# A mixer kernel on one Trainium2 core: first phase in blocks of 512 tokens, attention products on quarters of the array, queries turned by VectorE

## The diff under test

The main stream no longer works on the parts of one batch but on 9 blocks of 512 consecutive tokens of the flattened 4608; block j holds the last 64·j tokens of batch j-1 (`UB`) and the first 512-64·j of batch j (`UA`). A block has 12 `up` and 12 `down`, each of 12 matmuls with 512 columns. The residual's low part moves from VectorE to GpSimd (`add_low`), and x2 is stored once per block in up to two pieces. Hidden activations have two buffers, and `uh`, `ul`, `x2` a ring of two.

`SC` and `PV` take operands on partitions 0-63 or 64-127 and write to partitions 0-63 or 64-127 of two neighbouring banks, so that each matmul is 64x64 on one quarter of the array: 16 matmuls per full tile for each, 8 per short one. The zero padding is gone, and with it the memsets.

Queries of batches 1 to 7 come as 32x32 blocks as the keys do, turned by a second VectorE block transpose; 16 more DMAs per tile replace one, 8 of them issued from ScalarE's queue (after the first three tiles). `TQ` remains in the prologue only. Values come in four DMAs per tile (two for the short one) instead of one.

All loops are unrolled. In the prologue parts of `M` (`MP`) stand between the attention jobs, and warm-ups ahead of `PV.2` and `PT.4` are gone.

```diff
-    SPLIT = [0, S // (2 * P) * P, S]
+    BW = 512
+    NB = B * S // BW
+    def share(kind, b):
+        cut = BW - REM * b
+        return (0, cut, b, REM * b) if kind == "UA" else (cut, S, b + 1, 0)
+    GROUPS = [("up", 0), ("up", 1)]
+    for f in range(KF):
+        GROUPS += [("down", f)] + ([("up", f + 2)] if f + 2 < KF else [])
+    PLAN = {1: "SC.0", 3: "PT.0", 6: "SC.1", 7: "PV.0", 8: "PT.1", 9: "SC.2", 10: "PV.1",
+            11: "PT.2", 12: "SC.3", 13: "PV.2", 14: "PT.3", 15: "SC.4", 16: "PV.3", 17: "PT.4", 18: "PV.4",
+            19: "M.0", 20: "M.1", 21: "UA.0 UA.1", 22: "UA.2 UA.3"}
+    REST = {4: "UB.0 UB.1", 5: "UB.2 UB.3"}
...
                 elif kind == "SC":
                     for g in range(PAIRS):
-                        for a in range(2 if t < KS else 1):
-                            c0 = (2 * g + a) * CHUNK
-                            last = nc.tensor.matmul(bank[:, c0:c0 + CHUNK], q_t[:, t % 2, g, a, :],
-                                                    k_t[:, t % 2, g, a * CHUNK:(a + 1) * CHUNK], start=True, stop=True)
+                        for e in range(2):
+                            for a in range(n // CHUNK):
+                                r, s = slice(e * D, (e + 1) * D), slice(a * CHUNK, (a + 1) * CHUNK)
+                                last = nc.tensor.matmul(two[s, e, g * CHUNK:(g + 1) * CHUNK], qt[r, g, s], kt[r, g, s],
+                                                        start=True, stop=True)
...
                 elif kind == "PV":
-                    for h in range(H):
-                        last = nc.tensor.matmul(bank[0:n, h * D:(h + 1) * D], p_buf(i, t)[0:n, h, 0:n],
-                                                nat_tile(i, "v", t)[:, h, :], start=True, stop=True)
+                    for g in range(PAIRS):
+                        for e in range(2):
+                            for a in range(n // CHUNK):
+                                r, s = slice(e * CHUNK, (e + 1) * CHUNK), slice(a * CHUNK, (a + 1) * CHUNK)
+                                last = nc.tensor.matmul(two[s, e, 256 + g * D:256 + (g + 1) * D], pt[r, g, s],
+                                                        vt[r, g, a, :], start=True, stop=True)
...
+            def token_down(kind, b, c, bank):
+                s0, s1, _, _ = share(kind, b)
...
+                for s in range(KS):
+                    a0, a1 = max(s0, s * P), min(s1, (s + 1) * P)
+                    for x in (xh, xl) if a0 < a1 else ():
+                        turned, rows_ = bank[:, a0 - s0:a1 - s0], ident_r[:, a0 - s * P:a1 - s * P]
+                        if a1 - a0 == P:
+                            nc.tensor.matmul(turned.bitcast(F32R), x[:, s, cs], rows_, is_transpose=True,
+                                             start=False, stop=False)
+                        else:
+                            nc.tensor.matmul(turned, x[:, s, cs], rows_, start=False, stop=False)
...
+            def load_queries(j, step, t, n):
+                for g in (n % 2 * 2, n % 2 * 2 + 1):
+                    nc.scalar.dma_start(*block_of(qn, q_in, b, t, 1, n // 2, g)).then_inc(q_loaded[t], DMA)
...
+            def turn(b, t):
+                before = (b, t - 1) if t > 0 else (b - 1, KS)
+                dve.wait_ge(side_full, number[("SC",) + before])
+                for buf, dst, loaded, ready in ((kn, k_t, k_loaded, k_t_ready), (qn, q_t, q_loaded, q_t_ready)):
+                    dve.wait_ge(loaded[t], b * (4 * PAIRS * DMA))
+                    nc.vector.transpose(dst[:, :, 0:rows(t)].bitcast(U32),
+                                        blocks(buf, b, t).bitcast(U32).rearrange("p (g s) -> p g s", g=PAIRS)
+                                        ).then_inc(ready, 1)
...
-            with pe.Fori(0, B - 1) as i:
-                body(i, SIDE, False)
-            body(B - 1, LAST_SIDE, True)
+            for j in range(NB):
+                for g, (kind, f) in enumerate(GROUPS):
+                    if kind == "up":
+                        up(j, f)
+                    else:
+                        down(j, f)
+                    for job in behind(j, g):
+                        side_job(job)
```

More of the change, by code:

```diff
@@ L101, in build @@
[L101 to L122, removed]
@@ new lines, in build @@
+    for n, (kind, t) in enumerate(turn_of):
+        a, c = ((0, 1), (4, 5), (6, 7))[n % 3]
+        if kind == "Q":
+            BANKS["TQ", 0, t], BANKS["TK", 0, t] = (a,), (c,)
+        elif kind == "UA":
+            BANKS["UA", 0, t], BANKS["UA", 0, t + 1] = (a,), (c,)
+        else:
+            BANKS[kind, 0, t] = (a,) if kind == "PT" else (a, c)
+    BANKS["M", 0, 0], BANKS["M", 0, 1] = (2,), (3,)
+    for job in SEQ[len(PRO):]:
+        one = {"TQ": 1, "PT": 0}.get(job[0], job[2] % 2)
+        BANKS[job] = (0, 1) if job[0] in ("SC", "PV") else (one,)
@@ L129, in build, with tile_no @@
+    number = {job: n + 1 for n, job in enumerate(SEQ)}
+    parts = {}
+    for job in SEQ:
+        if job[0] in TWO_PART:
+            parts[job] = len(parts) + 1
+    in_bank = {n: [job for job in SEQ if n in BANKS[job]] for n in range(8)}
+    def tile_no(b, t):
+        return b * NT + t
     with ExitStack() as ctx:
@@ L352, in build @@
         NSP = 4 * KC
+        NP = B // 2
         X2_AT = NJ - 17
@@ L518, in store_out @@
                                      out_tile[bb * REM:(bb + 1) * REM, n % 2, :]).then_inc(s, DMA)
-            def pair(j, last):
-                if not last:
+            for j in range(NP):
+                if j < NP - 1:
                     sp.wait_ge(full, j * NJ + job_no(("U", NU - 1)))
@@ L764, in pair @@
                         o_out(j, m)
[L765 removed]
+                    if j < NP - 1 and X2_AT <= n < X2_AT + X2_PIECES:
                         split_x2(j + 1, n - X2_AT)
[L768 to L774 removed]
         @block.vector
         def _(dve):
[L779 removed]
@@ new lines, in _ @@
+            for j in range(NB):
+                if j > 0:
+                    residual(j - 1)
+                for g, (kind, f) in enumerate(GROUPS):
+                    if kind == "up":
+                        hidden(j, f)
+                    if j == 0 and g == 1:
+                        turn(1, 0)
+                    for job in behind(j, g - 1) if g > 0 else []:
+                        if job[0] == "SC":
+                            softmax_norm(job[1], job[2])
+                    for job in behind(j, g):
+                        if job[0] == "SC":
+                            softmax_shift(job[1], job[2])
+                            n = later(job[1], job[2]) + 1
+                            if n < (B - 1) * NT:
+                                turn(1 + n // NT, n % NT)
+                        elif job[0] in TWO_PART:
+                            side_job(job)
@@ L1008, in gate_low @@
                 r.then_inc(g_lo, 1)
-            def pair(j, last):
-                gates = [m for kind, m in PHASE2 if kind == "SP"]
+            dve.wait_ge(bias_loaded, DMA)
+            for j in range(NP):
                 for n in range(NJ):
@@ new lines, in side_job @@
+            def side_job(job):
+                kind, b, t = job
+                for n in BANKS[job]:
+                    place_ = in_bank[n].index(job)
+                    if place_ > 0:
+                        pe.wait_ge(*emptied(in_bank[n][place_ - 1]))
+                bank = banks[BANKS[job][0]]
+                n = rows(t) if kind in ("TQ", "TK", "SC", "PT", "PV", "WT") else P
+                if kind in ("TQ", "TK"):
+                    pe.wait_ge((q_first if kind == "TQ" else k_first)[t], DMA)
+                    src = nat["q" if kind == "TQ" else "k"][0:n, t, :]
```

904 lines of the change are left out of this document (430 added, 474 removed), and 6 rows, old and new, of the table SIDE.

## The program it belongs to

```python
scores = q_c @ k_c^T / 8        # per chunk of 64 tokens and head
attn   = exp(scores - max); attn /= sum + 1e-9
x      = attn @ v_c             # -> [8, 576, 512]
h      = relu(x^T @ w_tok1) @ w_tok2      # 576 -> 256 -> 576, over tokens
u      = x + h^T
x2     = u + relu(u @ w_ch1) @ w_ch2      # 512 -> 1536 -> 512, over channels
h      = relu(x2 @ w_in); a, g = halves of h
out    = (a * (w_spatial @ layernorm(g) + b_spatial)) @ w_out
```

## The kernel as it stood

| | |
|---|---|
| median of 3 runs | 1360.96 us (1359.4 to 1361.09) |
| profiled execution | 1359.22 us, span 1357.4 us |
| TensorE matmul busy | 1343.2 us, 9485 records |
| VectorE, ScalarE, GpSimd busy | 528.3, 418.6, 64.2 us |
| DMA | 70.57 MB in 183429 packets, mean 52 GB/s |
| granted TensorE clock | full in all slices |

### One profiled run, no edit

One profiled execution on the slowest core, in us unless ns is written; L12 is line 12 of the kernel. 1 busy time (PEld: TensorE's weight loads), 2 busy tenths in 40 slices (PEclk: granted clock), 3 DMA queues, 4 the chain that ended last, 5 costly groups with the idle time before them and its releaser, 6 DMA issues.

```text
span 1357.4 us, 26091 instructions
## 1 busy us (share of the span) xinstructions
PE 1343.2 (99%) x9485; PEld 1291.7 (95%) x9485; DVE 528.3 (39%) x1167; ACT 418.6 (31%) x843; POOL 64.2 (5%) x45
## 2 busy tenths in 40 slices
PE   9999999999999999999999999999999999999998
PEld 9999999999999999999999999999998998998997
DVE  3343234234224324423432342234563463463461
ACT  6532133123213312321321331123433433433332
POOL 3800000000000000000000000122000000000000
PEclk9999999999999999999999999999999999999999
DMA  9523021212302211220230210312021021021002
GB/s 251 127 53 67 21 42 42 40 38 40 66 22 44 54 26 43 55 45 25 53 67 21 42 34 1 130 47 90 1 87 55 0 76 63 0 70 70 1 1 70
DMA packets 183429, 70.57 MB, mean 52 GB/s; under 512 B 159184, under 2 KB 171088, under 8 KB 183312
## 3 DMA queue, kind: packets, MB, share of 16 engines
q1 hardware_dynamic: 183312, 68.98, 20.2%
HBM read 50.05 MB, written 18.87 MB: 51 GB/s over the span
## 4 chain that ended last, share of the span: by engine, by line
PE 99%; issue 1%; ACT 0%; POOL 0%; POOLq 0%
PE bank L1053 31%; PE bank L1206 23%; PE bank L1188 23%; PE bank L1131 5%; PE bank L1115 5%; PE bank L1071 4%; PE bank L1144 3%; PE bank L1106 1%; PE bank L1079 1%; PE bank L1122 1%; PE bank L1225 1%; PE bank L1149 0%; PE bank L1148 0%; PE bank L1082 0%; PE bank L1165 0%
## 5 line engine op out<-in xcount | busy, mean ns | idle before, releaser
L832 DVE SCALAR_TENSOR_TENSOR hidl<-bank,hidh 128x256 fp32r<-128x256 f32 (+1 forms) x192 | 88.0, 458 | 438.6 <-ACT hidh L649 438.6
L1206 PE MATMUL bank<-hidh,w2h 128*128 128x256 f32 (+1 forms) x768 | 237.1, 309 | 0.0
L1188 PE MATMUL bank<-uh,w1h 128*128 128x256 f32 (+1 forms) x768 | 228.3, 297 | 7.8 <-issue 7.8
L1188 PE MATMUL bank<-uh,w1l 128*128 128x256 f32 (+1 forms) x768 | 227.3, 296 | 0.0
L1188 PE MATMUL bank<-ul,w1h 128*128 128x256 f32 (+1 forms) x768 | 227.3, 296 | 0.0
L1206 PE MATMUL bank<-hidh,w2l 128*128 128x256 f32 (+1 forms) x768 | 227.1, 296 | 0.0
L1206 PE MATMUL bank<-hidl,w2h 128*128 128x256 f32 (+1 forms) x768 | 226.7, 295 | 0.0
L649 ACT ACTIVATE hidh<-bank 128x256 fp32r<-128x256 f32 (+1 forms) x192 | 78.9, 411 | 456.6 <-PE bank L1188 456.6
L1188 PEld LDWEIGHTS bank<-uh,w1h 128*128 128x128 f32 x768 | 145.8, 190 | 9.9 <-issue 9.3
L1206 PEld LDWEIGHTS bank<-hidh,w2h 128*128 128x128 f32 x768 | 145.4, 189 | 1.6
L1206 PEld LDWEIGHTS bank<-hidl,w2h 128*128 128x128 f32 x768 | 145.6, 190 | 0.5
(11 more groups left out here) (158 smaller groups left out, 2356.7 us busy)
## 6 DMA issues: line engine op xcount, KB each, us to landing
x2l_raw<-x_scratch SPq DMA_DIRECT2D x32, 256.0 KB, 4.3
out<-out_tile SPq DMA_DIRECT2D x32, 256.0 KB, 2.0
qn<-in_q SPq DMA_DIRECT2D x30, 256.0 KB, 3.2
vn<-in_v SPq DMA_DIRECT2D x30, 256.0 KB, 3.9
kn<-in_k SPq DMA_DIRECT2D x448, 16.0 KB, 1.7
x_scratch<-x_half SPq DMA_DIRECT2D x8, 640.0 KB, 4.2
x_scratch<-x_half SPq DMA_DIRECT2D x8, 512.0 KB, 3.3
w1l_raw<-in_moe_w_ch SPq DMA_DIRECT2D x6, 512.0 KB, 9.1
```

The costliest lines, as they stand in the source:

```text
L832: return nc.vector.scalar_tensor_tensor(lo, src, 0.0, hi.bitcast(F32), op0=ALU.max, op1=ALU.subtract)
L1188: last = nc.tensor.matmul(hid_bank[g % 2][:, 0:width(h)], w, x, start=(c == 0 and e == 0), stop=(c == KC - 1 and e == 2))
L1206: last = nc.tensor.matmul(acc_bank[c][:, 0:n], w, x, start=(f == 0 and e == 0), stop=(f == KF - 1 and e == len(ops) - 1))
```

## A guess before measuring

TensorE's stream was taken as the bound, so its costs were summed record by record: terms of -72.7 us on the profiled 1359.2 gave 1286.5, with 1.7 us for the median 1288. The range was 1254 to 1357 us.

## Measured

Change in run time: -1.1%.

The changed kernel took 1345.65 us (median of 4 runs, 1341.46 to 1347.09), the kernel before 1360.66 on the same chip: a ratio of 0.9886, 95% interval 0.9863 to 0.9909. So 15 us came off where 73 were forecast. The direction was right and the time lies in the range, but by rival 5's road, not by the forecast's. The profiled execution of after took 1341.46 us, the shortest of its four; the others took 1345.5 to 1347.1.

What follows compares the result with a forecast made beforehand.

Steps and rivals of the forecast that it cites:

- rival 5: Queries or values come late, so TensorE waits once per tile: 1.5 us x 40 tiles, 1348 us; chance 0.05.
- records that don't overlap: Rival on `SC` and `PV`: quarters don't overlap, 0.058 us a record, +29.9 us instead of -37.1, 1355 us; chance 0.26.
- DMA issues: Loads issued by SyncE and ScalarE stay hidden, priced at nothing; if cover fails, a late tile costs 1 to 2 us.
- Prologue: Start to first `up`, expected near 46 us: part of the quarters' gain is lost there, +1 us (-3 to +5).
- Block edges: An allowance of +2 us in the sum for `SC.0` and the edges of blocks.
- Quarters: `SC` and `PV` on array quarters: overlap with starts in order, 0.029 us a record, -37.1 us; forecast's chance 0.42.
- rival 2: Overlap of four quarters at once in `SC` and `PV`, 0.0145 us a record, 1254 us; chance 0.12.
- Blocks of 512: Up and down in 512-column matmuls at 0.227 us instead of 256 and 320 columns: -26.0 us.
- unrolled loops: First phase's loop turns: six turns' TensorE idle of 7.8 us plus a modelled tail disappear, -8.8 us.
- narrow shares: `UA` and `UB` shares below 256 columns cost 0.115 us a matmul; with the halved tiles +11.5 us together.
- rival 3: Narrow shares run at the plain fp32 rate, 0.25 us for 128 columns, with quarters overlapping: 1307 us; chance 0.04.
- VectorE's second turn: Block transpose of queries, 0.70 us per tile ahead of the softmax's second half: stays behind TensorE, tight at `SC.0` to `PT.0`.

Runs made afterwards that it cites:

- e1: The changed kernel with tile 4's values asked for ahead of the next batch's tile 1 keys and queries on SyncE's queue; 1298.37 us.
- e11: `e9_dve_values_first` with token weights issued behind the values of tiles 0 and 1, and ScalarE's first eight query issues ahead of `PV.3`'s copy; 1290.13 us.
- e9_dve_values_first: On `e6_act_queries_early` with ScalarE's query issues later and block 0's tile 3 values earlier: VectorE's low part of `PV`.n ahead of `softmax_norm` of n+2; 1295.8 us.
- e5_v_behind_qk: e1 with the prologue's DMAs for batch 0's values put behind all of its queries and keys on SyncE's queue; 1298.77 us.
- e7_all_queries_on_sp: e1 with all query blocks issued by SyncE and none by ScalarE; 1357.54 us in one run.
- e6_act_queries_early: `e5_v_behind_qk` with channel weights earlier and half of the second batch's tile 0 and 1 queries issued by ScalarE in the prologue; 1293.53 us.
- e2_same_quarter: The changed kernel with `SC` and `PV` loops turned so that eight records in a row stand on the same quarter; 1359.55 us in one run.

## Looking back

### Why the prediction was wrong

By the step that it stands in, in us of the profiled executions. `e1` is `e1_v4_early`, `e11` is `e11_weights_before_values`:

| stretch | before | forecast | after | e1 | e11 |
|---|---|---|---|---|---|
| start to first `up` | 45.7 | near 46 | 60.2 | 55.1 | 55.4 |
| block 0 | | 98 | 117.6 | 114.7 | 108.0 |
| blocks 1 to 5, mean | | 98 | 100.9 | 93.8 | 93.9 |
| start of the second phase | 937.6 | 864.9 | 920.2 | 876.5 | 870.5 |
| second phase | 419.8 | 419.8 | 419.5 | 419.5 | 419.5 |

(864.9 is 937.6 less the sum of 72.7.) That the time lies in the range is luck: the range reached up to 1357 for records that don't overlap, and they do overlap. Two errors of opposite sign met in between, quarters that were cheaper than forecast and waits that the sum had at nothing.

- **The step that failed: DMA issues, "All priced at nothing".** The prediction counted SyncE's 77 us of issues in a block of 98, and saw "the closest being `v` of tile 4, about 8 us early". The load is asked for in time in the order of the program, but its issue stands behind 24 others at 0.47 to 0.5 us each; its real lead was minus 1.4 us. The share of the queue (77 of 98) was nearly right and said nothing: SyncE issues for 73 of block 2's 99 us in after, where the values are late, and for 74 of 93 in e1, where they are not. The place in the queue decided. Measured: 37.4 us of waiting for values, of which e1 takes away 31.2; with the lower clock behind the waits it is 38.6 us in the blocks (43.7 between the spans of after and e1, less the 5.1 ahead of the first `up`). The fallback price, "a late tile costs 1 to 2 us", was too low by a factor of three: tile 4 alone cost 5 to 7.
- **Prologue, "+1 (-3 to +5)"**: +14.5 in after, +9.4 in e1, whose prologue is the same. TensorE's waits there are 3.6 to 4.1 and 3.7 us for `xl` and 1.6 for `ml`, and the granted clock is at its lower level for much of 15 to 45 us. VectorE's softmax of tile n + 2 stands ahead of the low part of `PV`.n, whose bank TensorE wants: `e9_dve_values_first` turned this round and the waits for `xl` fell by 1.5 and 0.9 us. Values, in eighteen DMAs instead of five, push the token weights back on SyncE; after has no wait for them, and it shows as soon as queries and keys come first (2.0 us in `e5_v_behind_qk`, 7.5 in `e9_dve_values_first`, none in `e11_weights_before_values`). But no variant came under 55.1, 9 us late. What sets this rest stays open: that it is VectorE's chain was only argued, and no run gave GpSimd its product back.
- **Block edges, "+2"**: block 0 was not counted as different from the others. It is 11 to 21 us longer, in e1 and the variants built on it (24 in `e7_all_queries_on_sp`). SyncE begins it behind the prologue's issues (tile 2's keys of batch 1 are asked for at 69 us in `e6_act_queries_early`), and the waits for values, `q_t` and `prob` there sum to 13 us in e1. The granted clock of that block is 0.93. How much of the block's loss comes from the order of issues was not isolated.
- **Quarters, -37.1**: that records of different quarters overlap held; that starts stay in order, from which the size came, did not. A record costs 0.0145 us and not 0.029: four records start within 20 ns, where the forecast had the second record of a matmul hold up the next one's. Full 0.829, short 0.815, per batch 8 x (0.83 - 1.78) + (0.82 - 0.89) + (0.82 - 1.27) = -8.1, in all -65. This is rival 2 but for the short jobs (0.82 where it had 0.57, -71 in all), 28 us better than forecast, and it accounts for 3.5 of the 4 us by which the undisturbed block (93.8) is shorter than 98. The Trainium skill's section Performance Considerations in TensorEngine Tiling (Array Packing) warned of about 60 cycles a matmul, from which the prediction had an estimate of 25 ns a record and -47; the trace's 14.5 ns is less. Its Key Properties, that tiles load and multiply in parallel, agree with the trace.
- **Blocks of 512, "-26.0"**: about -21. Over some 2,250 neighbouring starts of the first phase at full clock a 512-column matmul takes 0.2284 us and not 0.227 (three starts of after's block 2 are 345.74, 345.97, 346.20), and before, 256 and 320 columns took 0.1196 and 0.1465, a little less than the 0.120 and 0.147 of the sum: 2592 x 0.2284 - 2304 x 0.2661 = -21.
- **Confirmed at their price:** unrolled loops, no wait at a turn, -8.8; narrow shares at 0.112 where 0.115 was said, and rival 3 (0.25) is out: the eighteen matmuls of batch 1's `UB` pair, of 64 and 128 columns, cost 0.112 each too. VectorE's second turn (0.67 us) shows in no wait but block 0's first.
- **Rival 5** was given 0.05 and 1348 us. It is what happened, for values, in one place per block instead of in every tile. Its price was put at 1.5 us x 40 tiles; it came as 6.2 us x 6 (5.1 to 7.0 over the job's own price), and in three smaller waits.

The terms in their measured size sum to 1357.4 - 72.7 - 28 = 1256.7 us of span. Against it e1 stands at 1296.0: 20.9 us in block 0 (114.7 - 93.8), 9.1 in the prologue, and 3.5 of the quarters' gain that lies in the prologue's shadow. Of the other 6 us, 5 are the term for blocks of 512; the small waits of e1's later blocks (3.6 us for `xl` and values) are hardly more than the +2 that the sum had for edges.

### What to carry to other kernels

Before a transfer is called hidden, write down what stands ahead of it on its queue at the moment that it is wanted, and multiply by the measured time of an issue; here a queue that was busy three quarters of the time had its values late or in time by order alone. Splitting a load into many small blocks costs the engine that issues them (here 0.5 us each, for 8 KB as for 16 KB), and the loads behind them start that much later. And where small matmuls go to parts of the array, walk the parts round-robin: the order of three loops was worth a factor of two in the job.

### What the runs showed of the hardware

- Four 64x64 quarters in fp32, 64 columns, each take a load and a matmul every 0.058 us, side by side, and the rate per quarter is the same whether one or four are in use. By the starts in the profile, records of different quarters don't start in program order; the look-ahead is a few records (the next quarter starts with the fifth of eight, in `e2_same_quarter`).
- Entering the quarters' form costs 0.09 us (0.318 from the last full matmul's start to the first quarter's, against 0.227).
- In a row of such matmuls an fp32r matmul of 64 columns and one of 128 cost 0.112 us alike, where one of 512 costs 0.227 to 0.23.
- Behind the wait of 4.3 us in block 2 the granted clock was at its lower level (1.2 GHz): the quarter job ran at about half rate and the next matmuls 0.43 us apart. From 354.12 us on they started 0.23 us apart again.
